# First masked head: keys before queries, bits copied by two engines, second score tile ahead of the next hash

## The edit

ScalarE's prologue rounds the keys of head 0 first and the queries after them; VectorE splits the keys before it makes the bits, and not behind its copy of them; of the four pieces of bits ScalarE now copies the two of the queries and VectorE the two of the keys (before: three and one). On TensorE, in head 0 alone, score tile 1 is issued ahead of the hash of head 1. No work is added or removed; other heads are as they were.

```diff
                 def head(h, p):
+                    first = isinstance(h, int) and h == 0
                     scores(h, p, 0)
                     transposes(h - 1, 1 - p, 4)
-                    hash_both(h + 1, 1 - p)
+                    if not first:
+                        hash_both(h + 1, 1 - p)
                     scores(h, p, 1)
+                    if first:
+                        hash_both(h + 1, 1 - p)
                     transposes(h - 1, 1 - p, 5)
...
                 def prologue():
+                    act.wait_ge(raw_in[0], 16)
+                    nc.scalar.activation(k_hh[0][:], raw[0][:, S:2 * S], ACT.Copy).then_inc(first_k_rounded, 1)
                     round_q(0, 0)
                     copy_q(0, 0)
-                    act.wait_ge(raw_in[0], 16)
-                    nc.scalar.activation(k_hh[0][:], raw[0][:, S:2 * S], ACT.Copy).then_inc(first_k_rounded, 1)
                     act.wait_ge(bits_made, 1)
-                    for to, at, c in ((q_hb, 0, 0), (q_hb, 0, 1), (k_lb, R, 1)):
-                        nc.scalar.activation(to[0][D:KB, c * HALF:(c + 1) * HALF],
-                                             bits[c * D + at:c * D + at + 2 * NB, :], ACT.Copy).then_inc(bits_placed, 16)
+                    for c in range(2):
+                        nc.scalar.activation(q_hb[0][D:KB, c * HALF:(c + 1) * HALF],
+                                             bits[c * D:c * D + 2 * NB, :], ACT.Copy).then_inc(bits_placed, 16)
...
                     dve.wait_ge(cleared, 5)
-                    make_bits(0, 0)
-                    dve.wait_ge(bits_made, 1)
-                    nc.vector.tensor_copy(k_lb[0][D:KB, 0:HALF], bits[R:R + 2 * NB, :]).then_inc(bits_placed, 16)
                     dve.wait_ge(raw_in[0], 16)
                     dve.wait_ge(first_k_rounded, 1)
                     nc.vector.tensor_tensor(k_lb[0][0:D, :], raw[0][0:D, S:2 * S], k_hh[0][0:D, :].bitcast(F32),
                                             ALU.subtract).then_inc(first_k_split, 1)
+                    make_bits(0, 0)
+                    dve.wait_ge(bits_made, 1)
+                    for c in range(2):
+                        nc.vector.tensor_copy(k_lb[0][D:KB, c * HALF:(c + 1) * HALF],
+                                              bits[c * D + R:c * D + R + 2 * NB, :]).then_inc(bits_placed, 16)
```

## The program it belongs to

```python
q_bits = (np.einsum('bhsd,dk->bhsk', q, proj) > 0).astype(np.int64)
k_bits = (np.einsum('bhsd,dk->bhsk', k, proj) > 0).astype(np.int64)
...
mask = q_bucket[:, :, :, None] == k_bucket[:, :, None, :]
scores = scale * np.matmul(q, k.transpose(0, 1, 3, 2))
scores = np.where(mask, scores, -1000000000.0)
scores = scores - np.max(scores, axis=-1, keepdims=True)
attn = np.exp(scores)
attn = attn / (np.sum(attn, axis=-1, keepdims=True) + 1e-09)
return np.matmul(attn, v).astype(np.float32)
```

## Baseline

| | |
|---|---|
| median of 3 runs | 683.03 us (683.0 to 684.14) |
| the profiled execution | 684.01 us, span 681.8 us |
| busy share of the span | TensorE 97%, ScalarE 56%, VectorE 53%, GpSimd 40% |
| head 0, query load issued, ScalarE's first pass over it | 1.18 us, 4.27 us |
| head 0, key load issued, median of these two loads to landing | 1.64 us, 3.3 us |
| ScalarE's passes in the prologue: queries twice, keys once | 0.84 us each |
| VectorE's `bits` (L527) starts, takes | 6.63 us, 0.68 us |
| VectorE's key split (L574) starts, takes | 7.92 us, 0.95 us |
| GpSimd's L617, three times: beside no subtraction of VectorE, beside L574, beside a row maximum | 1.46, 2.24, 1.46 us |
| the hash of head 1, between score tiles 0 and 1 of head 0 | starts at 10.15 us, 0.87 us |
| TensorE's waits between 24 and 200 us | 0.2 us in all |

### Profiler output for the unedited kernel

One profiled execution on the slowest core, in us unless ns is written; L12 is line 12 of the kernel. 1 busy time (PEld: TensorE's weight loads), 2 busy tenths in 40 slices (PEclk: granted clock), 3 DMA queues, 4 the chain that ended last, 5 costly groups with the idle time before them and its releaser, 6 DMA issues. The chain is left out here.

```text
span 681.8 us, 11479 instructions
## 1 busy us (share of the span) xinstructions
PE 660.0 (97%) x3722; PEld 523.5 (77%) x3722; DVE 362.5 (53%) x728; ACT 383.2 (56%) x786; POOL 276.0 (40%) x225
## 2 busy tenths in 40 slices
PE   6999999999999999999999999999999989999987
PEld 4676767777676658888888888888888978788866
DVE  6788888888887754111141111411114768885582
ACT  5777777777778655333343333433335567676674
POOL 6445345354452025444564445654444013332120
PEclk9899999999999999999999999999999999999999
DMA  4223212232120893000000000000000000000102
GB/s 154 66 78 104 63 63 65 68 107 70 63 65 19 232 315 81 0 0 0 1 0 0 0 0 0 0 0 0 0 0 31 2 1 1 1 1 32 62 1 92
DMA packets 26921, 31.33 MB, mean 46 GB/s; under 512 B 9664, under 2 KB 20880, under 8 KB 26896
## 3 DMA queue, kind: packets, MB, share of 16 engines
q1 hardware_dynamic: 26896, 31.01, 14.4%
HBM read 26.75 MB, written 3.15 MB: 44 GB/s over the span
## 5 line engine op out<-in xcount | busy, mean ns | idle before, releaser
L889 DVE SCALAR_TENSOR_TENSOR hid_l<-psT,hid_h 128x512 fp32r<-128x512 f32 x48 | 33.2, 692 | 207.0 <-ACT hid_h L869 207.0
L425 ACT ACTIVATE probs<-psS,scale_bias 128x768 f32<-128x768 f32 x96 | 95.1, 991 | 41.2 <-DVE scale_bias L509 41.1
L920 POOL TENSOR_TENSOR w_l<-w_raw,w_h 128x512 fp32r<-128x512 f32 x48 | 61.7, 1285 | 95.6 <-ACT w_h L858 95.6
L501 DVE TENSOR_REDUCE one_and_negmax<-psS 128x1 f32<-128x768 f32 x96 | 91.5, 953 | 7.7 <-PE psS L331 6.5
L344 PE MATMUL psT<-ident,probs 128*128 128x128 f32 x576 | 83.6, 279 | 2.8 <-ACT w_raw L434 1.2
L344 PEld LDWEIGHTS psT<-ident,probs 128*128 128x128 f32 x576 | 66.5, 142 | 25.6 <-issue 11.3
L869 ACT ACTIVATE hid_h<-psT 128x512 fp32r<-128x512 f32 x48 | 28.8, 600 | 93.7 <-PE psT L819 93.7
L925 POOL TENSOR_TENSOR w_l<-w_raw,w_h 128x512 fp32r<-128x512 f32 x48 | 61.9, 1289 | 34.2 <-ACT w_h L862 34.2
L819 PE MATMUL psT<-x_h,w_h 128*128 x192 | 74.8, 390 | 0.1
L819 PE MATMUL psT<-x_h,w_l 128*128 x192 | 74.7, 389 | 0.0
L833 PE MATMUL psS<-hid_h,w_h 128*128 128x512 f32 x192 | 74.7, 389 | 0.0
(11 more groups left out here) (188 smaller groups left out, 1425.0 us busy)
## 6 DMA issues: line engine op xcount, KB each, us to landing
raw<-qk SPq DMA_DIRECT2D x15, 768.0 KB, 4.5
w_raw<-w SPq DMA_DIRECT2D x16, 256.0 KB, 6.4
w_raw<-w SPq DMA_DIRECT2D x4, 1024.0 KB, 8.6
raw_v<-v_n SPq DMA_DIRECT2D x16, 192.0 KB, 2.3
out<-wqk_raw SPq DMA_DIRECT2D x11, 256.0 KB, 2.0
raw<-qk SPq DMA_DIRECT2D x2, 384.0 KB, 3.3
q_hb<-bits SPq DMA_DIRECT2D x30, 18.0 KB
k_lb<-bits SPq DMA_DIRECT2D x30, 18.0 KB
```

The costliest lines, as they stand in the source:

```text
L425: nc.scalar.activation(probs[j % 3][:].rearrange("p (c n) -> p c n", c=2), psS[:, j % 2, :, 0:HALF], ACT.Exp, bias=scale_bias[:, p, j, 1:2 ...
L501: nc.vector.tensor_reduce(row[:, p, j, 1:2], psS[:, j % 2, :, 0:HALF], AXIS.XY, ALU.max, negate=True).then_inc(rowmax_ready, 1)
L889: nc.vector.scalar_tensor_tensor(out=hid_l[s][:], in0=psT[:, s, 0:TOK], scalar=0.0, in1=hid_h[s][:].bitcast(F32), op0=ALU.max, op1=ALU.sub ...
L920: nc.gpsimd.tensor_tensor(w1_l[s][:], w1_raw[:, f, :, :], w1_h[s][:].bitcast(F32), ALU.subtract).then_inc(w1_split, 1)
```

## On the chip

The edit hardly moved the run time (+0.32%).

The changed kernel took 687.33 us, the median of 22 runs (686.4 to 688.95); the kernel before took 684.11 us in 22 runs beside them (682.82 to 688.17). The ratio on record is 1.0032, 95% interval 1.0017 to 1.0046: slower by about 0.3% (the two medians alone stand 3.22 us or 0.47% apart, slightly more than that interval has). The two ranges overlap: 6 of the 22 runs of the kernel before took 686.4 us or more, and all 22 of the changed kernel did. The profiled execution after took 687.63 us against 684.01 before, its span is 685.4 us against 681.8, and these 3.6 us are what the two traces have to explain.

The account below looks back on a forecast made before the run. From about 24 us TensorE does not wait, so only when the first masked head hands it a full queue moves the end. Gains of 0.15 to 0.4 us gave 683.03 - 0.25 = 682.8 us, range 681.5 to 683.9.

Parts of the forecast that it names:

- the price of a copy: Prologue: bits copied two by two end up to 0.3 us earlier, nearly all hidden behind filler; counted 0 to 0.1 us.
- the right suspicion: Prologue: query split stretches beside VectorE's copies (2.24 instead of 1.46 us), first score 0.4 us late, 684.6 us; slower: 0.10.
- The second score tile: Head 0: with the next hash no longer ahead, about 0.3 us reaches TensorE, worth 0.15 at half clock.
- The filler on TensorE: Prologue: TensorE's filler matmuls run from 6.43 to about 9.3 and hide nearly all of the bits' 0.3 us.
- The clock: TensorE, 19 to 21 us: half-clock stretch grows in the slower case, 684.6 us; removing it, about 1.6 us, would give 681.2.

## Looking back

### Why the prediction was wrong

The prediction was 682.8 us, a gain of a quarter of a microsecond; measured was 687.33 us against 684.11 us for the kernel before, a loss of 0.32% by the ratio of the runs.

**The main cause.** VectorE's two copies of the keys' hash bits took 2.85 us, 1.19 and 1.63, where the kernel before had one of 0.48. Passes of VectorE from SBUF to SBUF do not run beside GpSimd's products in these traces: the one that begins second stands still until the first is through. By rounding the keys first, the change moved GpSimd's query split (the queries less their rounded part) from 5.86 to 7.02 us, and so over VectorE's first copy; its next product followed at once, over the second. The first score moved from 9.23 to 11.00 us, the bias passes of the first and third score tile then fell under other GpSimd products (0.99 and 1.03 us where they had taken 0.40 and 0.16), and the exponential of the third tile was 3.63 us late, as the span then was (685.4 against 681.8). Shown from three sides: with GpSimd's next product held back until the bits were copied, the second copy took 0.36 us and the loss fell to 0.12%; with that copy back on ScalarE the time was that of before (ratio 0.9992, interval 0.9974 to 1.0010); and the unchanged kernel, with only its key split brought behind the start of a GpSimd product (by a copy of 0.56 us ahead of it that nobody reads), lost 0.34%. The Trainium skill, page "SBUF — State Buffer", section "SBUF: two separate sides", has an exclusive lock on a port pair that VectorE and GpSimd share: a GpSimd instruction, or a VectorE one with two inputs in SBUF or in a two-port mode, holds it to its end, and the one that starts later blocks. The traces here agree, both ways round: a VectorE subtraction of 0.95 us took 2.29 behind a GpSimd product, a GpSimd product of 1.46 took 2.24 behind the subtraction.

**The step that failed first: the price of a copy.** The prediction had the bits in place up to 0.3 us earlier by copying them two by two, and allowed VectorE's two copies no wait; they were in place at 10.77 us, where before they were at 9.01. It had the query split's end right (8.9, measured 8.90) and called that in time, but asked only whether TensorE would wait for it, not what VectorE did meanwhile. The one such copy of before, 0.48 us, was itself a wait: it began at 7.41, GpSimd's split ended at 7.67, the copy at 7.89. With GpSimd held back it took 0.36 us. A duration that ends a few tenths of a microsecond behind another engine's end is not a price.

**The wrong side of the right suspicion.** The prediction named this neighbourhood as its way to lose, since a GpSimd product had once taken 2.24 us instead of 1.46 beside a VectorE subtraction. It read that as GpSimd being stretched and let the query split be the victim, 0.4 us late. But in that row GpSimd began 0.04 us later than VectorE, and so waited; here GpSimd began first, its products took 1.88 and 1.46 us, and VectorE waited.

**The second score tile: right in its first step, lost in the second.** With the hash of head 1 put behind it, the tile was ready earlier. The prediction let VectorE's 0.32 us of idle time pass on to the second exponential; with the new order on TensorE alone, put into the kernel before, it came at 13.52 against 13.56 and the time was the same (ratio 1.0003, interval 0.9988 to 1.0018). The bias began 0.46 us earlier and ended with the same GpSimd product. The idle time ahead of the row maximum was not what held the exponential; the 0.57 us of a bias pass that needs 0.16 was.

**The filler on TensorE** (matmuls that only keep it busy until the bits are there) was taken as a bound that hides what the bits do. It hides a gain. A loss shows in full as soon as the bits come behind the filler's end, at 9.5 in the trace after.

**The clock.** A longer half-clock stretch was named as the way to a worse end, and the trace after does show TensorE at 1.2 GHz from about 12.4 to 19 us, behind its idle 1.5 us. It did stretch the score tile ahead of the third exponential, to 1.65 us from 0.98. But it is not the cause of the lateness in head 0: with the late key split in the otherwise unchanged kernel TensorE had full clock from 11 to 19 us, and that exponential came at 18.99 us, against 18.91, since its bias waited for GpSimd's end either way. (With twelve filler matmuls in place of seven the stretch only moved to 15 us, and the exponential came at 19.01.) A second stretch, behind the third transposes, stands in both profiled executions: from those transposes to head 1's first score it is 3.40 us before and 3.51 after, and 1.98 at full clock, with more filler. So it makes up 0.1 us of the 3.6 at most.

**What stays open.** How much of each ratio hangs on which engine begins first in a given execution. In the trace before, the key split began 0.04 us ahead of GpSimd's product (7.92 against 7.96, when the next head's data had landed), and in the unchanged kernel with the late split GpSimd began 0.04 us ahead (8.52 against 8.56); so near, other executions may well go the other way. That would fit the spread, but it is not shown: the kernel before took 686.4 us or more in 6 of its 22 runs, and 683.7 to 684.1 us were reached by three of twelve runs with the new prologue alone and by three of twelve of the unchanged kernel with the late split, and no trace of any of these was kept. A ratio here may thus be partly a share of executions, and not one fixed cost. A run of the kernel before with that order fixed by a wait wasn't tried. Nor is it settled how often the second half-clock stretch comes with and without the change.

### What to carry to other kernels

Before work is moved on VectorE, lay GpSimd's timeline beside it: in these traces a pass from SBUF to SBUF costs its own time plus whatever is left of the GpSimd instruction that began first, while a pass that reads PSUM costs its own time. Read a pass that is far longer than its like, or that ends just behind another engine's end, as a wait, though the profile counts it as busy. Where a few tenths of a microsecond decide who begins first, fix the order with a wait on the engine that has slack.

### What the runs showed of the hardware that I had not expected

- The size of the VectorE pass doesn't matter for this wait: a bias of 128x2 elements took 0.16 us alone, 1.03 behind GpSimd in the trace after, and 1.69 at most (in the unchanged kernel with the late key split). In the whole trace before, 45 of these passes began under a running GpSimd product, and all 45 ended 0.01 to 0.03 us behind its end.
- Passes that read PSUM were not held: the bits took 0.66 us beside the query split (0.68 before, beside it as well; 0.67 in later heads with GpSimd at rest), and the 17 row maxima that began under a GpSimd product in the trace before took 0.94 to 0.96 us, like the others. Clears, which read nothing, took 0.06 us beside a product.
- The profile's page counts the standstill as busy time: VectorE's share stayed at 53%, and none of these standstills is listed among VectorE's waits.
